# Two loads of the second layer's weights issued one layer earlier

**Profiler page.** How to read it: one execution, slowest core, us unless ns; L and a number is a source line. 1 busy time by engine, 2 the same in 40 slices (tenths; PEclk the granted TensorE clock), 3 DMA queues, 4 the chain that set the end, 5 groups by cost and what they waited for, 6 DMA issues and landing times.

```text
span 1129.7 us, 24251 instructions
## 1 busy us (share of the span) xinstructions
PE 1026.9 (91%) x10280; PEld 816.6 (72%) x10280; DVE 870.2 (77%) x948; ACT 779.8 (69%) x991; POOL 227.1 (20%) x380
## 2 busy tenths in 40 slices
PE   4488888888778999999999997999999999999997
PEld 3266666666667888777787876778888888888885
DVE  5966666565388888897887868999787878888885
ACT  1133444465598999989989987986776767676764
POOL 5087888880000010010010000000000000000000
PEclk7578999899989999999999999999999999999999
DMA  7823443323443333435234363430100001010000
GB/s 178 237 60 101 115 130 101 84 77 101 118 91 77 80 91 73 111 63 123 56 67 116 60 168 85 121 112 1 57 1 23 32 0 56 0 56 1 29 1 28
DMA packets 35104, 86.99 MB, mean 77 GB/s; under 512 B 4416, under 2 KB 12096, under 8 KB 35008
## 3 DMA queue, kind: packets, MB, share of 16 engines
q1 hardware_dynamic: 27584, 59.13, 17.3%
q0 software_dynamic: 6912, 25.17, 11.7%
q10 hardware_dynamic: 512, 1.31, 0.5%
HBM read 46.27 MB, written 14.16 MB: 53 GB/s over the span
## 4 chain that ended last, share of the span: by engine, by line
PE 34%; DVE 20%; ACT 12%; issue 6%; DMA 1%; ACTq 0%; DVEq 0%; POOLq 0%
PE o_ps L874 6%; PE o_ps L875 6%; PE o_ps L876 6%; PE h_ps L874 6%; PE h_ps L876 6%; PE h_ps L875 6%; DVE val L1098 5%; DVE den L1055 5%; ACT rec L962 4%; DVE pa L1061 3%; ACT rec L970 2%; DVE val L1082 2%; ACT pa L938 2%; DMA val<-pa 1%; DVE den L1089 1%
## 5 line engine op out<-in xcount | busy, mean ns | idle before, releaser
L874 PE MATMUL o_ps<-g_hi,w_hi_early 128*128 128x512 f32 x288 | 115.6, 401 | 20.8 <-DVE g_lo L1104 15.4
L951 ACT ACTIVATE g_hi<-val 128x1024 fp32r<-128x1024 f32 x96 | 102.0, 1062 | 41.8 <-DVE val L1098 36.1
L865 POOL DMA_DIRECT2D val<-pa x48 | 41.4, 862 | 424.5 <-DVE pa L1061 424.5
L874 PE MATMUL o_ps<-g_hi,w_hi_late 128*128 128x512 f32 x288 | 114.1, 396 | 10.4 <-DVE g_lo L1104 9.9
L1098 DVE SCALAR_TENSOR_TENSOR val<-den,val 128x1024 f32<-128x1024 f32 x96 | 117.4, 1222 | 5.0
L1082 DVE TENSOR_TENSOR val<-val,rec 128x1024 f32<-128x1024 f32 x96 | 117.0, 1219 | 5.5 <-DMA val<-pa 5.5
L1104 DVE SCALAR_TENSOR_TENSOR g_lo<-val,g_hi 128x1024 fp32r<-128x1024 f32 x96 | 117.7, 1226 | 2.0 <-ACT g_hi L951 2.0
L875 PE MATMUL o_ps<-g_lo,w_hi_early 128*128 128x512 f32 x288 | 113.9, 396 | 0.0
L876 PE MATMUL o_ps<-g_hi,w_lo_early 128*128 128x512 f32 x288 | 113.5, 394 | 0.0
L874 PE MATMUL h_ps<-x_hi,w_hi_early 128*128 128x512 f32 x288 | 112.3, 390 | 0.7 <-DVE x_lo L1108 0.4
L875 PE MATMUL o_ps<-g_lo,w_hi_late 128*128 128x512 f32 x288 | 112.9, 392 | 0.0
(11 more groups left out here) (114 smaller groups left out, 2175.4 us busy)
## 6 DMA issues: line engine op xcount, KB each, us to landing
val<-pa POOLq DMA_DIRECT2D x48, 512.0 KB, 4.6
w_raw<-w SPq DMA_DIRECT2D x16, 768.0 KB, 5.1
kv_run<-kv_n SPq DMA_DIRECT2D x24, 384.0 KB, 3.8
x_raw<-x_dram SPq DMA_DIRECT2D x12, 768.0 KB, 5.7
kq<-kq_t SPq DMA_DIRECT2D x44, 192.0 KB, 4.0
x_dram<-stage SPq DMA_DIRECT2D x12, 384.0 KB, 4.3
x_dram<-stage SPq DMA_DIRECT2D x6, 768.0 KB, 4.2
out<-stage SPq DMA_DIRECT2D x5, 768.0 KB, 4.1
```

The lines of the kernel that those rows point to most:

```text
L874: nc.tensor.matmul(dst, hi, rhs_hi, start=first, stop=False)
L951: act_fn(g_hi[:, n % 2], val[:, n % 2], ACT.Copy, scale=-1.0).then_inc(g_hi_ready, 1)
```

**Old kernel.**

| what | before |
|---|---|
| median of 3 runs | 1135.11 us (1135.09 to 1137.52) |
| profiled execution | 1131.52 us, span 1129.7 us |
| PE busy | 1026.9 us (91%) |
| VectorE (DVE) busy | 870.2 us (77%) |
| ScalarE (ACT) busy | 779.8 us (69%) |
| mean granted TensorE clock | 0.958 of full speed |
| loads `w_raw<-w` | 16 of 768 KB, median 5.1 us to landing |
| DMA adds `val<-pa` | 48 of 512 KB, median 4.6 us to landing |

**Computes.**

```python
x = attn_out                       # (3072, 384), float32
# layer 1: w_in (384, 2048), w_out (2048, 384)
h = x @ w_in
P = a[0] + a[1]*h + a[2]*h**2 + a[3]*h**3
Q = 1.0 + abs(b[0])*abs(h) + abs(b[1])*h**2
x = (P / (Q + 1e-06)) @ w_out
# layer 2: its own w_in, w_out
h = x @ w_in
sp = where(h > 20, h, log1p(exp(minimum(h, 20))))
out = (h * tanh(sp)) @ w_out
```

**Change tried.** SyncE's queue issues slabs 8 and 9, the first two of layer 2, right after the last slab of layer 1, ahead of its loop over the tiles. In the place where the first eight slabs of layer 2 stood, six are left.

```diff
             load_x(x1, 1, 1)
             for i in range(NP // 2 + 2, NP):
                 w.load(sp, w1, i)
+            for i in range(2):
+                w.load(sp, w2, NP + i)
             with sp.Fori(0, T - 2) as t:
                 store(x2, t, t)
                 load_x(x1, t + 2, t + 2)
             store(x2, T - 2, T - 2)
 
             sp.wait_ge(o_stored, 16 * 2)
             load_x(x2, 0, T)
-            for i in range(NP):
+            for i in range(2, NP):
                 w.load(sp, w2, NP + i)
             store(x2, T - 1, T - 1)
```

**Predicted.** The prediction took VectorE and ScalarE to hold the next blocks, limiting what TensorE keeps. 1135.11 less 3.9 us for VectorE's wait, with 0 us for the moved slabs, gave 1131.2 us, range 1129.0 to 1133.8 us.

**Outcome.** Run time went down by 0.59%.

The changed kernel takes 1128.91 us (median of 13 runs, 1126.82 to 1136.62) against 1135.11 us for the kernel before (median of 13 runs, 1130.51 to 1142.38). The ratio is 0.9941, 95% interval 0.9919 to 0.9964: 6.7 us less, between 4.1 and 9.2; the two medians alone are 6.2 us apart. The profiled execution took 1129.62 us, its span is 1127.8 us, mean granted clock 0.956. Busy times are those of before within 0.5 us (PE 1026.6, DVE 869.9, ACT 780.3, POOL 226.9), so what went is mainly waiting.

The account below looks back on a forecast made before the run.

Parts of the forecast that it names:

- the place and the mechanism: Border between layer 1's last two tiles: DMA add queued among four 768 KB transfers, VectorE waits 4.67 us for it.
- the main term: At layer 1's last border, VectorE's wait shrinks from 4.67 us to an ordinary border's 0.78 us, gaining 3.9 us.
- VectorE and ScalarE, not TensorE, set what is kept: Behind that border TensorE regains up to 3.96 us idle, but keeps no more than VectorE and ScalarE gain.
- the slabs cost nothing in the first tile: In layer 1's first tile each moved slab meets at most one DMA add: 0 us, at most 1.
- The strongest way to be slower: In layer 1's first tile each moved slab delays an add, 3.9 us twice, giving 1139.0 us; slower had chance 0.04.
- The base: Time of the kernel before, 1135.11 us, from which the forecast subtracted its gain.

**Why the prediction was right in direction and too small in size.**

The main cause is shown: at the border between the last two tiles of layer 1, two 768 KB weight loads were issued together with a store and an input load just ahead of a DMA add that VectorE needs 5.3 us later. The add took 9.9 us in place of 4.9, VectorE waited 4.67 us, and TensorE stood still 3.96 us and restarted at the lower clock. Without the loads in that burst the stretch from that store to the next fell from 78.39 to 73.65 us.

- The prediction named the place and the mechanism rightly: the burst at the border between the last two tiles of layer 1, the delayed add, VectorE's wait behind it. With the same loads left at that border but issued after the add the kernel took 1126.56 us against 1132.84, and the stretch 73.80 us, so taking away the collision alone is enough. With the burst put one border earlier a wait of 4.97 us appeared there and that stretch grew by 4.3 us.
- The step that failed is the size of the main term. The prediction let VectorE's wait shrink from 4.67 us only to 0.78 us, "4.67 - 0.78 = 3.9 us", as it expected an ordinary border to keep a wait of that length. It took the 0.78 us seen at one border for the price of a store and an input load. In fact nothing was left, and VectorE gained 4.76 us there. The trace of before had the answer: of the other borders of layer 1 only that one shows a wait for an add, where a 16 KB instruction transfer lies beside it and the add landed in 6.0 us; at three others with the same two transfers it landed in 4.9 us, below the 5.3 us that VectorE leaves it.
- That VectorE and ScalarE, not TensorE, set what is kept was right. TensorE's idle and slow matmuls gave back 5.7 us (3.96 idle, 1.7 at the lower clock), and 1.1 us of it went into a longer wait for VectorE one block later.
- That the slabs cost nothing in the first tile, "0 us for it, at most 1", held: the distance between the two traces is 2.60 us ahead of them and behind them. The reason given, that each meets at most one add with little traffic around it, was not put to the test: the slabs went out at 352.0 and 360.6 us, each in the gap ahead of an add's issue, and had all but landed at that issue. The changed kernel did lose 0.24 us elsewhere, at the border one tile before the burst, where the add took 6.2 us and VectorE's wait grew from 0.78 to 1.02 us. The prediction had no term for that, and its cause stays open.
- The strongest way to be slower, two stalls of 3.9 us in the first tile, did not occur, as no slab met an add on its way there. A single slab can delay an add: with one of the two left in the burst the add took 7.6 us and VectorE waited 2.38 us.
- The forecast time of 1131.2 us and its range of 1129.0 to 1133.8 us missed the measured 1128.91 us by 0.1 us at the edge. Of the 2.3 us between forecast and result 0.9 us is the mis-sized term, and the 0.24 us lost go the other way. The other 1.7 us stand in no row of the two traces. The base did not miss in this series, as the kernel before had a median of 1135.11 us over 13 runs as over the first three; but other series of it had medians of 1132.84 (22 runs) and 1133.77 us (17 runs), with single runs from 1127 to 1142 us. In a second series the changed kernel stood at 0.9955, 5.1 us below before, nearer to the 4.5 us that the traces give than to the first 6.2 us. So scatter between series is the likely source of the rest, though no run proves it, and the range should have allowed for it.

**What to carry to other kernels.**

When a small DMA sits on the critical chain, look at what the other queues issue in the microseconds around it; in this kernel weights wanted 20 us later did best before or after it, and moving them 8 us was worth as much as moving them 300, as far as the runs can tell. Ask how long the waiting engine leaves the DMA (here 5.3 us) and compare landing times with that, one border at a time: a wait seen at one place is not the price of all like it until its neighbours show it too. A gain of 0.4% needs a place in the trace: medians of 13 and of 22 runs of one kernel lay 2.3 us apart here, half of that gain.

**What the runs showed of the hardware.**

An add of 512 KB on GpSimd's queue landed in 4.6 us alone, 4.9 beside a store and a load that were nearly done, 7.6 with one more load of 768 KB queued on SyncE's and 9.9 to 10.2 with two. Its first packets moved some 1.7 us after its issue beside the store and the load, 4.2 us after it with one more load and 4.6 to 4.8 us with two; only with two did the add and a load then share the engines for 4.5 us. Beside a 16 KB instruction transfer one took 6.0 us in place of 4.9: the DMA view's rate falls to 13 to 14 GB/s for over a microsecond behind it, a sixteenth of the some 210 GB/s before. The length of the first stage, the same program each time, went with the granted clock from 291.0 us at 1.00 in the window of 100 to 200 us to 298.1 us at 0.93, which is more than the change brought.
